# First layer and a, b stage of a fused attention and MLP kernel in seven products in place of eight, with operands kept in DRAM

### What does this kernel compute?

```
# attention: batch 4, 8 heads, 576 positions, head_dim 64, causal window 32
# (heads 0-3), or every 4th of the last 128 positions (heads 4-7)
x = attention(q, k, v)           # -> (2304, 512)
h = x @ moe_w_in                 # (512, 2048)
g = np.maximum(0.01 * h, h)
x = g @ moe_w_out                # (2048, 512)
a = x @ moe2_w1                  # (512, 1024)
b = x @ moe2_w2                  # (512, 1024)
h = a * b @ moe2_w3              # (1024, 1024)
out = h @ moe2_w_out             # (1024, 512) -> (2304, 512), f32
```

### What does the change do?

The stages h and a/b are seen as 2x2 block matrix products: weights in quarters of 128 outputs by 256 inputs (a pair of blocks: two neighbouring output blocks for h, the w_1 and w_2 block for a/b), tokens in halves of 288. From batch 1 on each pair is computed by seven products (the Strassen form with seven products and chained sums) instead of eight. A product is 2 tiles x 3 terms = 6 matmuls of 288 columns; a pair took 48 matmuls and takes 42.

- Weights: in batch 0, which still runs the plain form, VectorE makes four sums of weight quarters for each pair, they are split into high and low parts, and the seven split operands of each pair are stored to DRAM (256 KB each). In batches 1 to 3 blocks of two operands (512 KB, 4 KB a partition) are loaded ready for use; the split on the chip is left to the other blocks.
- Activations: x and x1 are kept in f32 as well, VectorE makes four sums T1 to T4 of their quarters and the low parts, ScalarE the high parts.
- Results: in the bank of a pair partial sums are copied out by ScalarE between products (after P1, P6 and P7), and VectorE adds them to the other products.
- g is kept in halves (8 of 16 tiles): h and x1 each run in two halves, and x1's second half is added to its first.
- The high part of raw weight blocks moves from VectorE to ScalarE; the programs of all engines are unrolled, with a table of steps and due times; the attention's two score banks become one bank, and one that P2 uses.

```diff
-RAW = 8
-ATTN_RAW = 3
+RAW = 6
+QK_RAW = 3
+V_RAW = 5
 RING = 8
 TMP = 4
 LEAD = 6
-LOAD_LEAD = RAW
 PRE_BLOCKS = 2 * CF
...
+FAST = ("h", "ab")
+PRODUCTS = ("P1", "P2", "P3", "P4", "P5", "P6", "P7")
+SUMS = {"P5": 0, "P6": 1, "P3": 2, "P7": 3}
+PLAIN = {"P1": (0, 0), "P2": (0, 1), "P4": (1, 1)}
+HALF_STEP, PRODUCT_STEP = 1.6, 0.8
+def is_fast(b, stage):
+    return b > 0 and stage in FAST
+def is_make(b, stage):
+    return b == 0 and stage in FAST
+def product_order(pairs):
+    p0, p1 = pairs[:2]
+    order = [("P1", p0), ("P5", p0), ("P1", p1), ("P5", p1), ("P6", p0), ("P2", p0), ("P6", p1), ("P7", p0),
+             ("P2", p1), ("P7", p1), ("P4", p0), ("P3", p0)]
+    for i in pairs[2:]:
+        order += [("P1", i), ("P5", i), ("P4", i - 1), ("P6", i), ("P3", i - 1), ("P2", i), ("P7", i)]
+    return order, [("P4", pairs[-1]), ("P3", pairs[-1])]
...
+def batch_steps(b):
+    steps = []
+    for q in range(2):
+        x1 = [unit_steps(b, f"x1{q}", i, 4) for i in range(KD)]
+        if is_fast(b, "h"):
+            order, end = product_order(range(4 * q, 4 * q + 4))
+            steps += pair_steps(b, "h", order)
+            steps += x1[0][:1] + pair_steps(b, "h", end) + x1[0][1:]
+        else:
+            for f in range(CF * q, CF * q + CF):
+                steps += unit_steps(b, "h", f, 2)
+            steps += x1[0]
+        for unit in x1[1:]:
+            steps += unit
+    y = [unit_steps(b, "y", i, 4) for i in range(KD)]
+    if is_fast(b, "ab"):
+        order, end = product_order(range(CF))
+        steps += pair_steps(b, "ab", order)
+        steps += y[0][:1] + pair_steps(b, "ab", end) + y[0][1:]
+    else:
+        for i in range(CF):
+            steps += unit_steps(b, "a", i, 2) + unit_steps(b, "b", i, 2)
+        steps += y[0]
+    for unit in y[1:]:
+        steps += unit
+    return steps
+STEPS = [s for b in range(B) for s in batch_steps(b)]
+COUNT = len(STEPS)
+START = [sum(s.us for s in STEPS[:n]) for n in range(COUNT + 1)]
+BASE = [START[next(n for n, s in enumerate(STEPS) if s.b == b)] for b in range(B)]
...
+QUARTERS = ("B11", "T1", "T2", "B21", "T3", "B22", "T4")
+QUARTER_OF = {"P1": "B11", "P2": "B21", "P3": "B22", "P4": "T4", "P5": "T1", "P6": "T2", "P7": "T3"}
...
+SCORES_AT = {1: [24, 31.5, 39, 73, 80, 87, 94, 104, 114, 124, 134, 144]}
+for b in range(2, B):
+    SCORES_AT[b] = [2 + 12.2 * g for g in range(GROUPS)]
...
+for k, (n0, n1) in enumerate(MAKE_PAIRS):
+    where = at(max(START[FIRST_STEP[max(n1 - 4, 0)]], 5.0 * k))
+    plan("sums", where, k)
+    plan("sums high", where + 1, k)
+    plan("sums low", where + 2, k)
+    r = RAW_INDEX[n1]
+    plan("sums store", r + RAW + 2, k)
+for n in MAKES:
+    plan("ring store", RAW_INDEX[n] + RAW + 1, n)
...
+            def store_ring(n):
+                k = next(k for k, pair in enumerate(MAKE_PAIRS) if n in pair)
+                stage, i = pair_made(k)
+                sp.wait_ge(w_lo_made, splits(n))
+                for product, (row, col) in PLAIN.items():
+                    if MAKE_PAIRS[k][row] == n:
+                        blk, sub = OPERAND[stage, i, product]
+                        sp.dma_start(operands[stage][blk, :, sub, :],
+                                     w_op[:, n % RING, col].rearrange("p h n -> p (h n)").bitcast(F32)).then_inc(
+                                         ring_stored[n % RING], 16)
+            def store_sums(k):
+                stage, i = pair_made(k)
+                sp.wait_ge(sums_lo_dve, k + 1)
+                sp.wait_ge(sums_lo_pool, k + 1)
+                for product, q in SUMS.items():
+                    blk, sub = OPERAND[stage, i, product]
+                    sp.dma_start(operands[stage][blk, :, sub, :],
+                                 s_op[:, q].rearrange("p h n -> p (h n)").bitcast(F32)).then_inc(sums_stored, 16)
+            def load_block(n):
...
+                else:
+                    if b == 1:
+                        sp.wait_ge(sums_stored, 16 * 4 * len(MAKE_PAIRS))
+                        for e in range(RING):
+                            sp.wait_ge(ring_stored[e], 16 * ring_stores(e, len(BLOCKS)))
+                    sp.wait_ge(step_done, block_done(n - RING))
+                    sp.dma_start(w_op[:, n % RING].rearrange("p s h n -> p (s h n)").bitcast(F32),
+                                 operands[stage][i].rearrange("p s n -> p (s n)")).then_inc(op_landed[n % RING], 16)
...
+            def sums(k):
+                n0, n1 = MAKE_PAIRS[k]
+                for n in (n0, n1):
+                    dve.wait_ge(w_landed[RAW_INDEX[n] % RAW], 16 * (RAW_INDEX[n] // RAW + 1))
+                if k:
+                    dve.wait_ge(sums_lo_pool, k)
+                    dve.wait_ge(sums_lo_dve, k)
+                one, two = w_raw[:, RAW_INDEX[n0] % RAW, :], w_raw[:, RAW_INDEX[n1] % RAW, :]
+                a11, a12, a21, a22 = one[:, 0:2 * P], one[:, 2 * P:], two[:, 0:2 * P], two[:, 2 * P:]
+                dve.tensor_tensor(s_raw[:, 0, :], a21, a22, ALU.add).then_inc(sums_made, 1)
+                dve.tensor_tensor(s_raw[:, 3, :], a11, a21, ALU.subtract).then_inc(sums_made, 1)
+                dve.wait_ge(sums_made, 4 * k + 1)
+                dve.tensor_tensor(s_raw[:, 1, :], s_raw[:, 0, :], a11, ALU.subtract).then_inc(sums_made, 1)
+                dve.wait_ge(sums_made, 4 * k + 3)
+                dve.tensor_tensor(s_raw[:, 2, :], a12, s_raw[:, 1, :], ALU.subtract).then_inc(sums_made, 1)
+            def low_sums(k):
+                dve.wait_ge(sums_hi_made, k + 1)
+                dve.tensor_tensor(s_op[:, 0:2, 1, :], s_raw[:, 0:2, :], s_op[:, 0:2, 0, :].bitcast(F32),
+                                  ALU.subtract).then_inc(sums_lo_dve, 1)
...
+            def add_c11(b, stage, i):
+                wait_entry_free(dve, (b, stage, i, "A"))
+                dve.wait_ge(step_done, steps(b, stage, i, "P2"))
+                dve.wait_ge(partial_copied, copy_count(b, stage, i, "P1"))
+                user = USERS.index((b, stage, i))
+                dve.tensor_tensor(tmp[:, ENTRY[b, stage, i, "A"], 0:HALF], p2_ps[:, 0:HALF], partial[:, user % 2, 0, :],
+                                  ALU.add).then_inc(c11_made, 1)
...
+            def multiply_first(b, i):
+                pair = pair_count(b, "ab", i)
+                dve.wait_ge(step_done, steps(b, "ab", i, "P4"))
+                dve.wait_ge(c11_made, pair)
+                t = tmp[:, ENTRY[b, "ab", i, "A"], 0:HALF]
+                dve.tensor_tensor(t, unit(USERS.index((b, "ab", i)))[:, 0, 0:HALF], t, ALU.mult).then_inc(c21_used, 1)
+            def multiply_second(b, i):
+                pair = pair_count(b, "ab", i)
+                dve.wait_ge(c22_made, pair)
+                dve.wait_ge(c12_made, pair)
+                t = tmp[:, ENTRY[b, "ab", i, "A"], HALF:S]
+                dve.tensor_tensor(t, t, tmp[:, ENTRY[b, "ab", i, "B"], HALF:S], ALU.mult).then_inc(c_made, 1)
...
+            def quarters(b, x, part):
+                if part == 0:
+                    sum_quarter(b, x, "T1")
+                    low_quarter(b, x, "B11")
+                    low_quarter(b, x, "T1")
+                else:
+                    sum_quarter(b, x, "T2")
+                    sum_quarter(b, x, "T3")
+                    low_quarter(b, x, "T2")
+                    low_quarter(b, x, "B21")
+                    low_quarter(b, x, "T3")
+                    sum_quarter(b, x, "T4")
+                    low_quarter(b, x, "B22")
+                    low_quarter(b, x, "T4")
...
+            def high_ring(n):
+                act.wait_ge(w_landed[RAW_INDEX[n] % RAW], 16 * (RAW_INDEX[n] // RAW + 1))
+                if n >= RING:
+                    act.wait_ge(step_done, block_done(n - RING))
+                    if makes(n - RING):
+                        act.wait_ge(ring_stored[n % RING], 16 * ring_stores(n, n - RING))
+                copy(w_op[:, n % RING, :, 0, :], halves(w_raw[:, RAW_INDEX[n] % RAW, :])).then_inc(w_hi_made, 1)
+            def high_sums(k):
+                act.wait_ge(sums_made, 4 * k + 4)
+                if k:
+                    act.wait_ge(sums_stored, 16 * 4 * k)
+                copy(s_op[:, :, 0, :], s_raw[:]).then_inc(sums_hi_made, 1)
...
+            def copy_x(b, g):
+                act.wait_ge(pv_done, groups(b, g))
+                if g == 0 and b > 1:
+                    act.wait_ge(quarter_lo_made, quarter_count(b - 1, "x", "T4"))
+                for e in range(2):
+                    product, raw = x_piece(x_raw, e, g)
+                    last = copy(raw, product)
+                last.then_inc(x_copied, 1)
...
+            def copy_partial(b, stage, i, product):
+                act.wait_ge(step_done, steps(b, stage, i, product))
+                user = USERS.index((b, stage, i))
+                which = ("P1", "P6", "P7").index(product)
+                if user >= 2 and USERS[user - 2] in PAIRS_IN_ORDER:
+                    pair = pair_count(*USERS[user - 2])
```

(151 more changed lines are left out.)

714 lines of the change are left out of this document (474 added, 240 removed).

### Where does the old version spend its time?

How to read it: one execution, slowest core, us unless ns; L and a number is a source line. 1 busy time by engine, 2 the same in 40 slices (tenths; PEclk the granted TensorE clock), 3 DMA queues, 4 the chain that set the end, 5 groups by cost and what they waited for, 6 DMA issues and landing times.

```text
span 876.4 us, 17517 instructions
## 1 busy us (share of the span) xinstructions
PE 860.5 (98%) x6368; PEld 824.8 (94%) x6368; DVE 437.5 (50%) x816; ACT 343.7 (39%) x857; POOL 481.8 (55%) x384
## 2 busy tenths in 40 slices
PE   7999999999999999999999999999999999999998
PEld 3565999999999999999999999999999999999998
DVE  1667457556552257555664156645555155423440
ACT  3774344435542235344553235444553233101221
POOL 4655456666674357666665355666665355533540
PEclk9999999999999999999999999999999999999999
DMA  9762634444434243444444234444442422323201
GB/s 262 199 191 88 192 98 125 123 125 125 124 98 137 65 105 88 125 119 122 121 123 122 92 85 124 123 124 124 120 118 88 124 83 85 98 71 85 73 1 55
DMA packets 56911, 99.68 MB, mean 114 GB/s; under 512 B 6656, under 2 KB 16896, under 8 KB 56832
## 3 DMA queue, kind: packets, MB, share of 16 engines
q1 hardware_dynamic: 54528, 93.87, 37.5%
q10 hardware_dynamic: 2304, 4.72, 1.5%
HBM read 91.75 MB, written 6.82 MB: 112 GB/s over the span
## 4 chain that ended last, share of the span: by engine, by line
PE 89%; DMA 3%; POOL 3%; SPq 2%; ACT 2%; issue 1%; DVE 0%; POOLq 0%; ACTq 0%
PE unit_ps L774 76%; PE unit_ps L735 5%; PE o_ps L722 3%; DMA qk_raw<-attn_qk 3%; PE turn_ps L709 2%; PE score_ps L701 2%; PE score_ps L700 2%; POOL k_lo L383 1%; POOL w_lo L366 1%; POOL qk_hi L377 1%; ACT qk_hi L555 1%; SPq L269 1%; SPq L288 0%; ACT tmp L555 0%; SPq L279 0%
## 5 line engine op out<-in xcount | busy, mean ns | idle before, releaser
L366 POOL TENSOR_TENSOR w_lo<-w_raw,w_hi 128x512 fp32r<-128x512 f32 x224 | 325.1, 1461 | 238.5 <-DVE w_hi L435 232.0
L774 PE MATMUL unit_ps<-x_hi,w_hi 128*128 128x288 f32 x1024 | 221.8, 298 | 3.4 <-ACT tmp L555 3.4
L774 PE MATMUL unit_ps<-x_hi,w_lo 128*128 128x288 f32 x1024 | 220.0, 297 | 0.0
L774 PE MATMUL unit_ps<-x_lo,w_hi 128*128 128x288 f32 x1024 | 219.6, 296 | 0.0
L774 PEld LDWEIGHTS unit_ps<-x_hi,w_hi 128*128 128x128 f32 x1024 | 164.9, 190 | 4.3 <-issue 4.3
L774 PE MATMUL unit_ps<-g_hi,w_hi 128*128 128x288 f32 x768 | 165.8, 297 | 0.0
L774 PEld LDWEIGHTS unit_ps<-x_hi,w_lo 128*128 128x128 f32 x1024 | 165.5, 189 | 0.0
L774 PEld LDWEIGHTS unit_ps<-x_lo,w_hi 128*128 128x128 f32 x1024 | 165.4, 189 | 0.0
L774 PE MATMUL unit_ps<-g_hi,w_lo 128*128 128x288 f32 x768 | 164.4, 296 | 0.0
L774 PE MATMUL unit_ps<-g_lo,w_hi 128*128 128x288 f32 x768 | 164.4, 296 | 0.0
L383 POOL TENSOR_TENSOR k_lo<-qk_raw,qk_hi 128x448 fp32r<-128x448 f32 x48 | 65.4, 1362 | 121.1 <-ACT qk_hi L555 121.1
(11 more groups left out here) (48 smaller groups left out, 874.8 us busy)
## 6 DMA issues: line engine op xcount, KB each, us to landing
w_raw<-w SPq DMA_DIRECT2D x80, 256.0 KB, 3.0
qk_raw<-attn_qk SPq DMA_DIRECT2D x96, 208.0 KB, 3.8
w_raw<-w_in SPq DMA_DIRECT2D x64, 256.0 KB, 2.7
w_raw<-w_out SPq DMA_DIRECT2D x64, 256.0 KB, 2.6
w_raw<-w_c SPq DMA_DIRECT2D x32, 256.0 KB, 2.8
v_raw<-attn_v SPq DMA_DIRECT2D x48, 128.0 KB, 3.6
out_t<-tmp ACTq DMA_DIRECT2D x16, 288.0 KB, 2.2
m_raw<-w_last SPq DMA_DIRECT2D x8, 256.0 KB, 5.7
```

The source lines that it names most:

```text
L366: pool.tensor_tensor(w_lo[:, slot, :], w_raw[:, raw_slot, :], w_hi[:, slot, :].bitcast(F32), ALU.subtract).then_inc(w_lo_made, 1)
L774: last = pe.matmul(unit_ps[u % 2][:, half, 0:HALF], w[:, s % RING, cols], m[:, k0 + k, half * HALF:(half + 1) * HALF], start=first and k = ...
```

### What were the times without the change?

| what | value |
|---|---|
| time, median of 3 runs | 878.14 us (876.84 to 880.6) |
| time of the profiled execution | 878.26 us |
| its span | 876.4 us |
| TensorE (PE) busy | 860.5 us, 98% |
| VectorE (DVE) busy | 437.5 us, 50% |
| ScalarE (ACT) busy | 343.7 us, 39% |
| GpSimd (POOL) busy | 481.8 us, 55% |
| DMA | 99.68 MB, mean 114 GB/s |

### What was expected?

TensorE's gapless MLP matmuls were taken to set the time: 878 - 38 (matmuls) + 10 (copies) + 4 (transfers) + 6 (batch 0) + 4 (stage changes) = 864 us, forecast as 858 us for overlapping waits, range 842 to 888.

### What happened to the run time?

The edit cost 28.6% of the run time.

The changed kernel takes 1129.86 us (1123.2 to 1135.17, 4 runs) against 878.44 us, a ratio of 1.286 with a 95% interval of 1.278 to 1.293. It is slower by 251 us; the prediction named 858 us.

What follows compares the result with a forecast made beforehand.

Steps and rivals of the forecast that it cites:

- The wait for the stores in batch 0: Batch 0: sums wait for the previous pair's stores, ScalarE waiting in order, with 370 GB/s of loads and stores; 6 us.
- The saving: MLP matmuls on TensorE: 288 removed at 0.133 us each, 38.4 us less, about 840 us without any new wait.
- The waits for partial sums and at changes of stage: ScalarE's product copies: 0.2 us for each of 48 pairs, 10 us; 4 changes into sums of activations, 1 us each.
- The way to slower that was named: DMA queue holds only 286 GB/s; stores and operand loads stall TensorE 15 us a batch, about 900 us; slower overall 0.20.
- The clock: TensorE's clock is full throughout, so only fewer matmuls, or new waits, move the end; no time given for clock loss.
- The step from the sum, 864 us, to 858: Whole kernel: the added waits overlap each other, so the forecast was set at 858 us below the sum of 864.

### Why was the prediction wrong?

The forecast was 858 us, faster by 20; the kernel takes 1129.86 us, slower by 251.

The main cause, shown: in batch 0, which makes the operands for the later batches, ScalarE waits in its program order for the stores of each pair's weight sums to land, because the split sums have one buffer and their stores stand in the DMA queue behind a load that itself waits for the next pair's sums. TensorE's finished results are read out behind that wait. One pair followed another at 18.8 us where its matmuls take 6.4, and batch 0 took 368.5 us in place of 201.9. With that wait left out, at the same bytes (other weights stored in place of the sums) and the same work of the engines, batch 0 took 258.3 us and the whole 1014 us; with a second buffer 261.2 and 1021 us; with the stores issued two blocks earlier 277.5 and 1042 us.

Point by point:

- **The wait for the stores in batch 0.** This is the step that failed. The prediction named it, "the sums wait for the stores of the pair before, with ScalarE waiting in order", and took 6 us for it and the traffic together. The wait alone measured 110 us. From the first of a pair's four stores to the landing of the last passed some 7 us (112.92 to 120.1), and sum and split come before that, so even without the load in front the loop is longer than the 6.4 us of a pair, for each of 16 pairs. The load in front of the store, whose own wait the prediction had not followed, cost most: with the stores ahead of it 91 us came back. A term that repeats 16 times and closes on itself needs its period, not an allowance.
- **The making of the sums itself** had no term. With the sums neither made nor waited for, and the stores' bytes all there, batch 0 took 218.2 us, so 258.3 - 218.2 = 40 us are the sums in the order of the engines and the slots of raw blocks that they hold. The remaining 16 us over the 201.9 of the kernel before, in which everything else that the change brings to batch 0 is found, the transfers too, were not taken apart further.
- **The saving.** 288 matmuls of 133 ns, 38.4 us, was right as a count of matmuls (6368 before, 6080 after) and wrong as a gain. Between two kernels that differ only in whether a and b use seven products or eight, the a/b stage, where 48 matmuls fewer are 6.4 us, was 8.6 and 6.5 us longer with seven in batches 1 and 2, and 2.1 us shorter in the last batch, which is within the scatter of that stage over the kernels.
- **The waits for partial sums and at changes of stage** were taken at 10 us and 4 us. TensorE's waits in batches 1 to 3 of the changed kernel (us in total, times, longest) begin with:

```profile
PE unit_ps L1341 <- POOL g_lo L721: 36.4, 10, 7.4
PE unit_ps L1372 <- ACT partial L1060: 25.6, 20, 3.1
```

  The second line is the copies of partial sums, 25.6 us in place of 10. Of these 2.9 to 3.1 us fall at the start of each batch's a/b stage, 8.9 us in all: there ScalarE's high parts of the activations and their sums stand before the first copy in its order, from 602.13 to 606.36 us in batch 1. At no start of h did TensorE wait. The kernel has six changes of stage into sums of activations, three of them free by this, where the prediction counted four at 1 us. The first line had no term.
- **x1**, which no product was taken out of, is the largest part of what batches 1 to 3 lost: 226.2 us in place of 174.2. g is kept in halves, and at the start of a half of x1 in batch 3 TensorE waited 6.4 us for low parts of g from GpSimd; with these made on VectorE x1 took 190.6 us and the three batches 26 us less. That the halving itself costs the rest is argued here, and not shown.
- **The way to slower that was named**, a DMA that holds 286 GB/s and no more, would have given 900 us by another cause. It is refuted: in batch 0 the DMA moved 150 GB/s at a share of 0.46, and in the kernel without sums 343 GB/s at a share of 1.00, with TensorE at the full clock. The 286 GB/s was the mean of transfers of the kernel before and no ceiling.
- **The clock.** "Its clock is full throughout, so only fewer matmuls, or new waits, move the end" held for the kernel before and left out that a wait costs twice. After a 10 us gap the granted clock was 0.50, 1.2 GHz; the mean over batch 0 was 0.80, and over batches 1 to 3 0.91 to 0.96. Those three batches are 80.6 us longer than before although 38.4 us of matmuls are gone, so 119 us were lost. By the stretches TensorE stood idle 78 us in place of 4.5, and was busy for 584.2 us in place of 575.5 with the fewer matmuls: an estimate from these rows is 73 us of waits and 47 us of lower clock.
- **The step from the sum, 864 us, to 858**, on the ground that the waits overlap each other, rested on no row. The waits measured above did not make each other cheaper; the gaps made the matmuls behind them dearer.

How batch 0 adds up: 201.9 us before; 218.2 with all the change but the sums, and with all the stores' bytes; 258.3 with the sums made too, but not stored; 368.5 with the sums stored and their landing waited for. Of the excess of 252 us in the span, 167 us are this, 81 us batches 1 to 3, 4.5 us a later start.

### What carries over to other kernels?

Where work is slipped into the order of an engine that also empties the bottleneck's banks, work out the period of the slipped-in loop, with its landing and with every transfer that stands in front of its store in the queue, and hold it against the period of the bottleneck's work; one buffer and an in-order engine turn the difference into a stall each time round. Before counting matmuls saved on a TensorE that is 98% busy, ask what keeps it fed: here short products with a copy between them cost more than the eighth that they save wherever the engine that copies also had the attention's work. And put a gap's price higher than its length, as the matmuls behind it can run at the lower clock.

### What was not expected of the hardware?

- The DMA engines carried 343 GB/s at a share of 1.00 over 34 us, loads and stores of 256 KB mixed, where the main queue of the kernel before moved 286 GB/s over the time in which it was busy.
- After gaps of some 10 us TensorE ran at 1.2 GHz when the work was back: the 18 matmuls started between 122 and 127 us took 4.32 us busy, 240 ns each, against 133 ns for one at the full clock. So an a/b stage with seven products and small gaps, 414 matmuls at a mean clock of 0.90, was as long in busy time (58.5 us) as the same stage with eight products, 459 matmuls at the full clock (58.7 us).
- The low part of g, of 128x576, took GpSimd 1427 ns at the median and VectorE 1020 ns, and the low part of c, the same operation and shape, took VectorE 757 ns. Why g and c differ on VectorE was not looked into.
